# Moving a transposed MoE activation between partition quarters: 16 on-chip transfers per item in place of a DRAM buffer

**Trace summary.** One profiled execution on the slowest core, in us unless ns is written; L12 is line 12 of the kernel. 1 busy time (PEld: TensorE's weight loads), 2 busy tenths in 40 slices (PEclk: granted clock), 3 DMA queues, 4 the chain that ended last, 5 costly groups with the idle time before them and its releaser, 6 DMA issues.

```text
span 934.5 us, 17993 instructions
## 1 busy us (share of the span) xinstructions
PE 871.3 (93%) x6386; PEld 769.0 (82%) x6386; DVE 485.2 (52%) x805; ACT 414.9 (44%) x633; POOL 415.3 (44%) x265
## 2 busy tenths in 40 slices
PE   1879999989999997999999999979999999999997
PEld 1668988978988765899999798878989888898987
DVE  4978898988967243555554445622314141413230
ACT  5789889979773521223333232322213131313221
POOL 7556456567554356866598586440000101010101
PEclk9989999999999999999999999989999999999999
DMA  9714534634374248998989998632201002000000
GB/s 238 154 27 87 111 78 88 135 89 96 74 221 185 99 157 280 284 292 262 308 261 280 293 285 243 224 114 43 51 18 40 30 6 63 0 34 1 34 1 34
DMA packets 206666, 124.31 MB, mean 133 GB/s; under 512 B 168592, under 2 KB 192544, under 8 KB 206320
## 3 DMA queue, kind: packets, MB, share of 16 engines
q1 hardware_dynamic: 183328, 61.49, 28.0%
q0 software_dynamic: 10096, 36.23, 11.6%
q10 hardware_dynamic: 13152, 25.38, 7.2%
HBM read 88.00 MB, written 35.06 MB: 132 GB/s over the span
## 4 chain that ended last, share of the span: by engine, by line
PE 70%; ACT 7%; DVE 6%; issue 5%; DMA 5%; POOL 4%; SPq 2%; ACTq 0%; DVEq 0%; POOLq 0%
PE psum L2108 21%; PE psum L2081 11%; PE psum L2120 11%; PE psum L2067 9%; PE psum L468 3%; PE psum L1974 3%; PE psum L1906 3%; DMA arena<-x_by_expert 3%; PE psum L1932 2%; DMA h_turned<-arena 2%; PE psum L1924 2%; PE psum L1943 1%; PE psum L1889 1%; DMA y_dense<-arena 1%; SPq L572 1%
## 5 line engine op out<-in xcount | busy, mean ns | idle before, releaser
L2108 PE MATMUL psum<-x2t,ring 128*128 128x512 f32 x864 | 197.4, 389 | 0.7 <-DVE arena L1704 0.7
L2108 PEld LDWEIGHTS psum<-x2t,ring 128*128 128x128 f32 x864 | 162.0, 188 | 34.4 <-DVE arena L1704 1.0
L2081 PE MATMUL psum<-ring,f_ht 128*128 x744 | 138.3, 341 | 8.8 <-DVE f_ht L1732 8.8
L927 POOL DMA_INDIRECT out_dram<-arena x24 | 23.2, 966 | 275.1 <-ACT arena L1297 268.2
L2081 PEld LDWEIGHTS psum<-ring,f_ht 128*128 128x128 f32 x744 | 132.9, 192 | 13.4 <-issue 11.5
L2067 PE MATMUL psum<-ring,f_xt 128*128 x558 | 133.6, 393 | 6.4 <-DVE f_xt L1726 3.1
L1785 DVE TENSOR_TENSOR ab_f<-psum,a_sb 128x512 f32<-128x512 f32 x48 | 33.2, 691 | 193.4 <-ACT a_sb L1287 193.4
L2067 PEld LDWEIGHTS psum<-ring,f_xt 128*128 128x128 f32 x558 | 104.0, 188 | 29.6 <-issue 8.9
L2120 PE MATMUL psum<-wfold_half,ab 128*128 128x384 f32 x576 | 101.0, 334 | 0.0
L2120 PEld LDWEIGHTS psum<-wfold_half,ab 128*128 128x128 f32 x576 | 100.2, 188 | 0.5
L1287 ACT COPY a_sb<-psum 128x512 f32<-128x512 f32 x48 | 28.2, 587 | 154.4 <-PE psum L2108 146.1
(11 more groups left out here) (186 smaller groups left out, 1418.1 us busy)
## 6 DMA issues: line engine op xcount, KB each, us to landing
stage<-in_moe_w_dram POOLq DMA_DIRECT2D x28, 768.0 KB, 8.3
h_turned<-arena ACTq DMA_DIRECT2D x31, 512.0 KB, 5.9
arena<-h_turned SPq DMA_DIRECT2D x124, 128.0 KB, 4.0
y_dense<-arena ACTq DMA_DIRECT2D x31, 194.0 KB, 5.1
arena<-x_by_expert SPq DMA_DIRECT2D x124, 48.0 KB, 5.2
arena<-in_a_re_dram SPq DMA_DIRECT2D x24, 192.0 KB, 3.9
arena<-in_a_im_dram SPq DMA_DIRECT2D x24, 192.0 KB, 3.8
arena<-in_q_dram SPq DMA_DIRECT2D x24, 192.0 KB, 3.0
```

Source lines behind the costliest of these rows:

```text
L2081: last = mm(psum[:, 5, 0:DM], f_ht[x][:, j, :], w2_ring[y][:, bass.ds(pr, 1), j * DM:(j + 1) * DM].rearrange("p o c -> p (o c)"), start=(j ...
L2108: last = mm(psum[:, bank, :], m_half[m][x][:, kc, j * P:(j + 1) * P], x2t[y][:, kc, :], start=(kc == 0 and x + y == 0), stop=(kc == KC - 1 ...
```

**Old kernel.**

| what | value |
|---|---|
| time of the profiled execution, its span | 936.44 us, 934.5 us |
| PE busy over the span | 871.3 us (93%) |
| DVE, ACT, POOL busy | 485.2, 414.9, 415.3 us (52%, 44%, 44%) |
| queue q1 (SyncE's transfers): MB, share of 16 engines | 61.49, 28.0% |
| queue q10 (ScalarE's transfers): MB, share | 25.38, 7.2% |
| write of h, 512 KB: count, median from issue to landing | 31, 5.9 us |
| read of h, 128 KB: count, median from issue to landing | 124, 4.0 us |
| transposes of h (L1720): count, mean | 62, 710 ns |

**Task.**

```python
def _moe_ref(x, w_gate, w1, w2):          # x 3072x384, E = 8, F = 1024
    logits = x @ w_gate
    expert_idx = np.argmax(logits, axis=1)
    ...
    for e in range(E):
        mask = expert_idx == e
        xe = x[mask]
        h = np.maximum(xe @ w1[e], 0.0)
        ye = h @ w2[e]
        out[mask] = gate_w[mask, None] * ye

def _moe2_ref(x, w1, w2, w3, w_out):
    a = x @ w1
    b = x @ w2
    h = a * b @ w3
    return (h @ w_out)
```

**Change tried.** The DRAM buffer `h_turned` is gone. For each item and each pair of a quarter g (where a block is) and a quarter x (where it must go), one transfer copies 32 partitions x 256 floats (32 KB) from the transposed tile to its place in the rearranged one, from on-chip memory to on-chip memory. SyncE issues those of g = 0 and 1, ScalarE those of g = 2 and 3, both after `turn_h(i)`. One semaphore per buffer counts all 16.

```diff
-    h_d = nc.dram_tensor("h_turned", [3 * P, F], fp32).ap()
...
-        h_written = [sem("h_written_0"), sem("h_written_1"), v_loaded[0]]
-        h_loaded = [sem(f"h_loaded_{i}") for i in range(HD)]
+        h_moved = [sem(f"h_moved_{i}") for i in range(HD)]
...
+        def h_moves(i):
+
+            return 16 * NQ * NQ * (i // HD + 1)
+
+        def h_block(i, g, x):
+
+            return (hr[i % HR][x * QP:(x + 1) * QP, g * 2 * P:(g + 1) * 2 * P],
+                    hb[i % 2][g * QP:(g + 1) * QP, x * 2 * P:(x + 1) * 2 * P])
...
-            def read_h(i):
+            def move_h(i):
                 if i >= HR:
                     sp.wait_ge(relu_done, 2 * (i - HR + 1))
-                sp.wait_ge(h_written[i % HD], h_writes(i))
-                for x in range(NQ):
-                    sp.dma_start(hr[i % HR][x * QP:(x + 1) * QP, :].rearrange("p (s w) -> p s w", s=NQ),
-                                 h_d[i % HD * P:(i % HD + 1) * P, x * 2 * P:(x + 1) * 2 * P].rearrange("(s f) w -> f s w", s=NQ)
-                                 ).then_inc(h_loaded[i % HD], 16)
+                sp.wait_ge(th_done, 2 * i + 2)
+                for g in range(2):
+                    for x in range(NQ):
+                        sp.dma_start(*h_block(i, g, x)).then_inc(h_moved[i % HD], 16)
...
             def relu_h(i):
-                act.wait_ge(h_loaded[i % HD], h_reads(i))
+                act.wait_ge(h_moved[i % HD], h_moves(i))
...
-            def write_h(i):
+            def move_h(i):
                 if i >= HD:
-                    act.wait_ge(h_loaded[i % HD], h_reads(i - HD))
+                    act.wait_ge(h_moved[i % HD], h_moves(i - HD))
                 act.wait_ge(th_done, 2 * i + 2)
-                act.dma_start(h_d[i % HD * P:(i % HD + 1) * P, :], hb[i % 2]).then_inc(h_written[i % HD], 16)
+                for g in range(2, NQ):
+                    for x in range(NQ):
+                        act.dma_start(*h_block(i, g, x)).then_inc(h_moved[i % HD], 16)
...
                     if half == 0 and i >= 2:
-                        dve.wait_ge(h_written[(i - 2) % HD], h_writes(i - 2))
+                        dve.wait_ge(h_moved[(i - 2) % HD], h_moves(i - 2))
```

More of the change, by code:

```diff
@@ L663, in _ @@
                     load_rows(i + XR)
-                read_h(i)
+                move_h(i)
             for n in range(1, NB):
@@ L1253, in _ @@
             copy_xt(1)
-            write_h(0)
+            move_h(0)
             for i in range(1, NS):
@@ L1259, in _ @@
                     copy_xt(i + 1)
-                write_h(i)
+                move_h(i)
                 if i > LAG:
```

**Predicted.** TensorE limits the expert stage before; the change makes ScalarE's closed cycle 9.2 us, 0.9 us over the item. Some 27 items cost 24 us, less 5 us recovered: 19 us slower, 957 us, 8 in 10 between 938 and 970.

**Effect.** Change in run time: +7.9%.

With the change the kernel takes 1009.89 us (median of 4 runs, 1009.01 to 1010.93); the kernel before took 938.21 us beside it (4 runs, 934.02 to 940.92). The ratio is 1.079, 95% interval 1.0747 to 1.0832: 71.7 us slower, where 957 us had been forecast. The span of the profiled execution grew from 934.5 to 1009.0 us.

The account below looks back on a forecast made before the run.

Parts of the forecast that it names:

- TensorE sets the pace before: Expert stage, 345 to 632 us: TensorE is the limit, busy 271.12 of 287.00 us, so perfect transfers win at most 16 us.
- the cycle through ScalarE is hidden with some 2 us to spare: Expert stage before the change: the closed cycle over ScalarE and VectorE takes 6.3 us, within the item's 8.31 us by 2.0 us.
- The terms up to the end of the subtractions: Part of the cycle before: from the issue through row store, relu, copies and lower-half subtractions, put at about 4.7 us.
- the transposes with their gaps: Part of the cycle before: VectorE's two transposes of 0.71 us and the gaps, put at 1.6 us.
- seven more issues close the cycle and make it the limit: ScalarE issues eight transfers per item instead of one: 2.9 us more, a cycle of 9.2 us, 0.9 us over the item's time.
- an issue costs 0.42 us with its gap: Each of ScalarE's seven more issues, reckoned from SyncE's reads of h (303, 432 ns) and ScalarE's write (0.33 us).
- some 27 items pay: Expert stage: the 0.9 us excess per item is paid over some 27 items, 24 us in all.
- 5 us of idle time come back through the shorter way: Expert stage: without the 512 KB write, one landing per item and SyncE's in-order wait, 5 us of idle time return.

**Why the forecast was right in its direction and wrong in its size.**

The main cause: the change puts eight DMA issues per item where one was, in ScalarE's fixed order, and each on-chip issue holds ScalarE for 0.61 us. The time went from 938.2 to 1009.9 us, where 957 us had been forecast. With seven such issues added to the kernel before and the DRAM way of h left as it was, the kernel took 1014.2 us. The eight issues last 5.04 us, where the one took 0.33 us, and they stand in a closed cycle (transposes on VectorE, issues, row store, relu and copies on ScalarE, subtractions on VectorE, transposes of the next item) whose other parts take 5.5 us in most items. So an item takes 10.65 us on average, 8.33 us before; thirty such steps are 69.5 of the 71.7 us lost.

Point by point:

- That TensorE sets the pace before, and the cycle through ScalarE is hidden with some 2 us to spare: right. The cycle was put at 6.3 us, which leaves 6.0 us beside the one issue of 0.33 us; those parts measured 5.5 us, so the slack was nearer 2.5 us. (The terms up to the end of the subtractions add up to 4.6 us and not 4.7; the transposes with their gaps, put at 1.6 us, took 1.3 us, from 475.61 to 476.92 us in the changed kernel.)
- That seven more issues close the cycle and make it the limit: right. With two of ScalarE's eight left out an item took 9.3 us, again the block of issues and 5.5 us. With store and relu moved ahead of the issues, and all work done, the kernel took 968.3 us, 41.6 us less.
- That an issue costs 0.42 us with its gap: wrong, and this is the step that failed. In the changed kernel the median was 0.613 us, with the gap 0.64 us. The seven added issues were put at 2.9 us and cost 4.7 us. With 5.5 us for the rest, the cycle became 10.65 us and not 9.2, so the excess over the item's time was 2.3 us and not 0.9.
- Why the price was too low has two parts. It was read from transfers with DRAM on one side (303 ns least and 432 ns median for reads of h, 0.33 us for the write), while the new ones have both ends on chip: issued one by one with nothing else going on, 32 rows took 0.507 us on chip and 0.303 us to or from DRAM. And several in a row in this stage cost more than one by itself: with seven issues to DRAM added per item these took 3.9 us in the mean, 0.56 us each with the gap, and the kernel took 993.9 us. So even for the kind of transfer that the forecast looked at, 0.42 us was too little; that is 1.0 us of the 1.8 us by which the seven were underrated, the on-chip destination is the other 0.8 us. What stretches the issues is not known.
- How the miss of 53 us divides: the dearer cycle over the 27 items of the forecast is 38 us, three more steps are 7 us, the 5 us that did not come back are 5 us, and 2 us lie outside the thirty steps.
- That some 27 items pay: nearly right; 31 items make 30 steps.
- That 5 us of idle time come back through the shorter way: wrong. With five transfers per item, as before, but on chip and the other eleven left out, the kernel took 935.4 us against 935.8 for the kernel before (ratio 1.0, 0.9976 to 1.0024). And with SyncE's read of h put one item later in the kernel before it took 938.6 against 935.6 us: the in-order wait for the write fell from 73.8 to 18.1 us, and a wait of 66.1 us for the row stores came in its place. h is used two items after it is transposed; 5.9 and 4.0 us of landing fit into the 16.6 us of two items.
- Not forecast: TensorE's own matmuls slowed down. Those of "down" took 156.4 us in all, 138.3 before, 18.1 us more. The groups of 24 took 4.35 us in the steady items of the kernel before. In the changed kernel eleven of 31 took 6.0 to 7.2 us, the others 4.4 us; the mean granted clock was 0.72 over a group of 6.00 us, 1.00 over one of 4.42 us, and 0.965 over the whole span, 0.987 before. All eleven follow an idle gap of about 2 us or more, but so do seven of the others (one of 3.10 us took 4.42 us), so the gap right before does not settle it. Little of this adds to the time: TensorE waits for the cycle on the other engines, and a group that takes longer shortens that wait. The steps are already explained by the block of issues and 5.5 us.

What the other readings would have meant was tested too. The profile put 227.5 us of ScalarE's idle time before relu down to the landing of transfers. Relu in fact starts 0.1 us after the row store's issue ends (482.74 + 0.55 us, relu at 483.39), and that stands behind the eight issues in program order; with seven transfers added that nobody reads, relu's idle time was much the same, 226.6 us put down to three releasers (138.7, 55.4 and 32.5 us). SyncE's eight issues have no part in the loss either: with them left out the kernel took 1009.9 us, as with them. They are a second limit, 8.8 and 9.3 us in two items of the trace, that shows only once ScalarE has fewer: with four on ScalarE the kernel took 959.2 us with eight on SyncE and 945.1 us with four.

The Trainium skill, page "DMA: Bandwidth & Descriptors", section "Issuing engines are not separate DMA queues", says that starting DMAs on several engines saves only the sequencer's time to initiate them, usually small relative to the DMA. For one transfer this trace agrees, 0.61 us of issue beside 2.7 us to landing; but eight in a row take 5.04 us, longer than one landing, and that time is what the change costs. The same page, section "Rules for kernel authors", states that an on-chip access pattern may step whole partitions only in its leading dimension, with an exception for some destinations. By that rule, the exception aside, the 16 blocks of this arrangement cannot be joined into fewer transfers with both ends on chip; no run here shows it.

**What to carry to other kernels.**

Price a DMA by what it holds up in the queue that issues it, not by its bytes or its landing, and take the price from issues of the same kind in a row and under the load of the stage: here an on-chip one took 0.51 us alone and 0.67 us with its gap as one of seven in the expert stage, one from chip to DRAM 0.30 us alone and 0.56 us as one of seven there. Before a change adds instructions to an engine with idle time, follow the closed cycle through that engine's program order and write down its slack; ScalarE, 44% busy, had some 2 us of it in an item of 8.31 us. The detour through DRAM lay behind two items of work, and taking it away won nothing (935.4 us against 935.8).

**What the runs showed of the hardware that was not expected.**

- The duration of an issue by itself depends on where both ends lie: 0.302 to 0.320 us with one end in DRAM, 0.464 to 0.508 us with both on chip, 0.468 us with both in DRAM. Rows (32 or 128) and bytes per row (256 B or 1 KB) changed it by at most 0.05 us.
- On-chip issues one behind the other took 0.591 us on SyncE, 0.613 us on ScalarE. It was 0.612 us on ScalarE with SyncE's share left out, so SyncE's on-chip issues do not slow ScalarE's here.
- Issues can stretch in a busy stage: to 1.74 us for one on chip, and for those to DRAM from 0.308 us at least to a median of 0.455 us; a block of seven to DRAM took between 3.1 and 5.0 us. The cause was not isolated.
- Groups of the same 24 matmuls took 4.4 us or 6.0 us and more after idle gaps of 2.0 us, with a mean granted clock of 1.00 in one of the first and 0.72 in one of the second (453.77 and 475.98 us in the changed kernel).
